# All five engines' call orders of a fused attention and MLP kernel written anew

### Which function is being tuned?

```python
for t in range(S):                       # B, H, S, D = 4, 8, 768, 48
    cur = np.einsum('bhd,bhe->bhde', u[None] * kt, vt)
    y[:, :, t] = np.einsum('bhd,bhde->bhe', rt, state + cur)
    state = wt[:, :, :, None] * state + np.einsum('bhd,bhe->bhde', kt, vt)
# y -> x: (3072, 384)
h = x @ w_in                             # 384 -> 1024
solu = h * softmax(h)
ln = (solu - mu) / np.sqrt(var + 1e-06) * g_ln
x = ln @ w_out                           # 1024 -> 384
out = np.maximum(x @ w_in2, 0.0) ** 2 @ w_out2   # 384 -> 2048 -> 384
```

### Which lines change?

A pair such as (20, 24) holds the places of the two halves (or of the two token tiles). The entries of turn 1, and of the first of the two rows that repeat for the later turns, cut:

```diff
 PE_AT = [
...
-    {"level": ((1, 0), (4, 6), (10, 12), (11, 13), (15, 14), (16, 17)), "bonus": (5, 3), "k_natural": 19, "output": 22, "state": 26, "read_state": 21,
-     "hidden1": ((2, 7), (8, 9)), "ln": (18, 20), "narrow": (23, 24, 25)},
...
-    {"level": ((1, 2), (6, 11), (10, 14), (16, 15), (23, 22), (24, 25)), "bonus": (5, 7), "k_natural": 31, "output": 34, "state": 38, "read_state":
-     33, "hidden1": ((4, 9), (18, 19)), "ln": (27, 35), "narrow": (39, 41, 42), "up": (3, 8, 12, 21, 26, 29, 32, 37), "down": (0, 13, 17, 20, 28, 30,
-     36, 40)},
...
+    {"level": ((3, 0), (7, 2), (9, 10), (12, 11), (13, 16), (15, 17)), "bonus": (4, 14), "k_natural": 18, "output": 22, "state": 26, "read_state":
+     21, "hidden1": ((1, 5), (6, 8)), "ln": (19, 20), "narrow": (23, 24, 25)},
...
+    {"level": ((4, 5), (8, 6), (13, 15), (14, 16), (23, 22), (25, 24)), "bonus": (3, 7), "k_natural": 31, "output": 35, "state": 38, "read_state":
+     33, "hidden1": ((0, 10), (18, 19)), "ln": (26, 34), "narrow": (39, 41, 42), "up": (1, 9, 11, 20, 27, 29, 32, 37), "down": (2, 12, 17, 21, 28,
+     30, 36, 40)},
...
 DVE_AT = [
...
-    {"bonus": (1, 0), "carry": ((3, 2), (6, 5), (10, 8), (16, 11), (20, 24), (34, 33)), "w_products": 4, "scores": ((13, 14), (15, 17), (21, 22), (26,
-     25), (27, 30)), "output": 37, "state": 42, "x_low": 40, "max": (12, 18), "gate": (19, 28), "variance": (23, 31), "normalise": (29, 32), "ln_low":
-     (35, 36), "y_low": 41, "piece": {6: 7, 7: 9, 8: 38, 9: 39}},
...
+    {"bonus": (0, 1), "carry": ((2, 3), (6, 5), (9, 8), (11, 13), (16, 17), (30, 34)), "w_products": 4, "scores": ((12, 21), (18, 23), (20, 25),
+     (22, 26), (24, 28)), "output": 37, "state": 41, "x_low": 40, "max": (14, 15), "gate": (19, 29), "variance": (27, 31), "normalise": (32, 33),
+     "ln_low": (35, 36), "y_low": 42, "piece": {6: 7, 7: 10, 8: 38, 9: 39}},
...
 ACT_AT = [
...
-    {"side": ((0, 1), (12, 13), (15, 22)), "right": ((3, 4), (7, 6), (9, 8), (14, 10), (18, 19)), "place": (20, 24), "level5": (21, 25), "k_natural":
-     27, "output": 29, "x_high": 34, "exp": (11, 16), "squares": (17, 23), "ln_high": (26, 28), "narrow": (31, 35, 36), "y_high": 37, "repack": 32,
-     "piece": {6: 2, 7: 5, 8: 30, 9: 33}},
...
+    {"repack": 31, "side": ((8, 2), (11, 13), (18, 20)), "right": ((3, 4), (6, 5), (7, 9), (10, 12), (16, 17)), "place": (21, 23), "level5": (22,
+     25), "k_natural": 26, "output": 29, "x_high": 35, "exp": (14, 15), "squares": (19, 24), "ln_high": (27, 28), "narrow": (32, 34, 36), "y_high":
+     37, "piece": {6: 0, 7: 1, 8: 30, 9: 33}},
...
```

More of the change, by code:

```diff
@@ L50 @@
 SP_AT = [
[L51 to L56, removed]
@@ new lines @@
+    {"load_w": 7, "load_odd": 10, "load_k": 12, "repack": 11, "load_r": 1, "load_v": 16, "keep": {23: 3}, "load_w2": {17: 0, 18: 2, 20: 4, 19: 5,
+     21: 6, 22: 8, 23: 9, 25: 13, 24: 14, 26: 15}},
+    {"load_w": 8, "load_odd": 13, "load_k": 11, "repack": 10, "load_r": 3, "load_v": 9, "store": 12, "load_w2": {4: 0, 3: 1, 5: 2, 6: 4, 7: 5, 8:
+     6, 9: 7, 10: 14}},
+    {"load_w": 5, "load_odd": 7, "load_k": 10, "repack": 8, "load_r": 9, "load_v": 13, "load_w2": {11: 0, 12: 1, 13: 2, 14: 3, 15: 4, 16: 6, 17:
+     11, 18: 12}},
@@ L71 @@
[L71 to L76, removed]
@@ new lines @@
+    {"level": ((3, 0), (7, 2), (9, 10), (12, 11), (13, 16), (15, 17)), "bonus": (4, 14), "k_natural": 18, "output": 22, "state": 26, "read_state":
+     21, "hidden1": ((1, 5), (6, 8)), "ln": (19, 20), "narrow": (23, 24, 25)},
+    {"level": ((1, 5), (11, 7), (16, 21), (17, 22), (23, 26), (24, 27)), "bonus": (3, 12), "k_natural": 31, "output": 34, "state": 37,
+     "read_state": 33, "hidden1": ((0, 6), (14, 15)), "ln": (30, 35), "narrow": (38, 39, 40), "up": (2, 4, 8, 13, 18, 25, 28, 36), "down": (41, 9,
+     10, 19, 20, 29, 32, 42)},
@@ new lines @@
+    {"level": ((3, 8), (5, 9), (12, 13), (15, 14), (22, 21), (23, 24)), "bonus": (4, 10), "k_natural": 31, "output": 35, "state": 39,
+     "read_state": 33, "hidden1": ((1, 6), (17, 18)), "ln": (29, 34), "narrow": (37, 40, 41), "up": (2, 7, 11, 19, 25, 27, 30, 38), "down": (0, 16,
+     20, 26, 28, 32, 36, 42)},
+    {"level": ((7, 1), (8, 3), (13, 9), (15, 14), (22, 21), (24, 23)), "bonus": (0, 2), "k_natural": 31, "output": 35, "state": 38, "read_state":
+     34, "hidden1": ((5, 6), (18, 19)), "ln": (30, 36), "narrow": (39, 40, 41), "up": (4, 10, 17, 20, 25, 28, 32, 37), "down": (11, 12, 16, 26, 27,
+     29, 33, 42)},
@@ new lines @@
+    {"level": ((4, 5), (8, 6), (13, 15), (14, 16), (23, 22), (25, 24)), "bonus": (3, 7), "k_natural": 31, "output": 35, "state": 38, "read_state":
+     33, "hidden1": ((0, 10), (18, 19)), "ln": (26, 34), "narrow": (39, 41, 42), "up": (1, 9, 11, 20, 27, 29, 32, 37), "down": (2, 12, 17, 21, 28,
+     30, 36, 40)},
+    {"level": ((3, 2), (6, 7), (12, 11), (13, 14), (21, 20), (23, 22)), "bonus": (5, 4), "k_natural": 31, "output": 35, "state": 39, "read_state":
+     33, "hidden1": ((1, 8), (17, 18)), "ln": (30, 34), "narrow": (37, 38, 41), "up": (0, 9, 15, 19, 25, 28, 32, 40), "down": (10, 16, 24, 26, 27,
+     29, 36, 42)},
@@ L90 @@
[L90 to L101, removed]
@@ L102 @@
-    {"bonus": (2, 0), "carry": ((3, 1), (6, 5), (9, 8), (19, 13), (24, 18), (34, 30)), "w_products": 4, "scores": ((7, 10), (11, 12), (20, 17), (23,
-     21), (28, 29)), "output": 40, "state": 45, "x_low": 46, "max": (14, 26), "gate": (16, 31), "variance": (25, 35), "normalise": (32, 36), "ln_low":
-     (39, 41), "square": (15, 22, 27, 33, 37, 38, 42, 43), "y_low": 44},
+    {"bonus": (0, 2), "carry": ((1, 3), (5, 6), (8, 9), (10, 12), (14, 16), (26, 15)), "w_products": 4, "scores": ((11, 17), (13, 19), (18, 21),
+     (20, 22), (23, 24)), "output": 31, "state": 33, "x_low": 34, "piece": {0: 25, 1: 27, 2: 28, 3: 29, 4: 30, 5: 32}, "masks": 7},
@@ new lines @@
+    {"bonus": (0, 1), "carry": ((2, 3), (6, 5), (9, 8), (11, 13), (16, 17), (30, 34)), "w_products": 4, "scores": ((12, 21), (18, 23), (20, 25),
+     (22, 26), (24, 28)), "output": 37, "state": 41, "x_low": 40, "max": (14, 15), "gate": (19, 29), "variance": (27, 31), "normalise": (32, 33),
+     "ln_low": (35, 36), "y_low": 42, "piece": {6: 7, 7: 10, 8: 38, 9: 39}},
+    {"bonus": (0, 1), "carry": ((2, 3), (6, 7), (12, 10), (16, 17), (20, 29), (43, 42)), "w_products": 4, "scores": ((15, 25), (18, 27), (23, 31),
+     (26, 34), (32, 36)), "output": 46, "state": 49, "x_low": 51, "max": (9, 24), "gate": (14, 33), "variance": (28, 39), "normalise": (38, 41),
+     "ln_low": (44, 47), "square": (8, 11, 21, 22, 37, 40, 48, 50), "y_low": 52, "piece": {10: 5, 11: 13, 12: 19, 13: 30, 14: 35, 15: 45}},
@@ new lines @@
+    {"bonus": (2, 0), "carry": ((4, 3), (7, 9), (11, 12), (18, 22), (27, 29), (40, 31)), "w_products": 6, "scores": ((8, 14), (15, 16), (19, 21),
+     (25, 26), (35, 33)), "output": 49, "state": 52, "x_low": 53, "max": (13, 28), "gate": (20, 39), "variance": (34, 43), "normalise": (36, 44),
+     "ln_low": (45, 47), "square": (17, 23, 30, 38, 42, 46, 50, 51), "piece": {16: 1, 17: 5, 18: 10, 19: 24, 20: 32, 21: 37, 22: 41, 23: 48}},
+    {"bonus": (0, 1), "carry": ((2, 3), (11, 5), (12, 8), (17, 10), (25, 20), (35, 26)), "w_products": 4, "scores": ((14, 6), (15, 9), (22, 18),
+     (24, 23), (29, 30)), "output": 40, "state": 44, "x_low": 42, "max": (13, 28), "gate": (19, 32), "variance": (27, 37), "normalise": (34, 38),
+     "ln_low": (39, 41), "square": (7, 16, 21, 31, 33, 36, 43, 45), "y_low": 46},
@@ new lines @@
+    {"bonus": (0, 1), "carry": ((2, 3), (6, 5), (14, 11), (19, 17), (24, 23), (37, 36)), "w_products": 4, "scores": ((7, 10), (12, 13), (20, 28),
+     (26, 29), (31, 32)), "output": 43, "state": 44, "x_low": 46, "max": (15, 25), "gate": (18, 30), "variance": (22, 33), "normalise": (27, 35),
+     "ln_low": (40, 41), "square": (9, 16, 21, 34, 38, 39, 42, 45), "take_block": 8},
+    {"bonus": (2, 0), "carry": ((3, 1), (5, 6), (10, 9), (15, 12), (20, 16), (37, 34)), "w_products": 4, "scores": ((11, 8), (13, 14), (21, 22),
+     (23, 24), (27, 29)), "output": 41, "state": 44, "x_low": 45, "max": (17, 26), "gate": (18, 30), "variance": (25, 35), "normalise": (32, 36),
+     "ln_low": (39, 40), "square": (7, 19, 28, 31, 33, 38, 42, 43), "y_low": 46},
@@ L112 @@
-    {"side": ((0, 5), (14, 20), (23, 29)), "right": ((3, 4), (9, 7), (15, 12), (18, 21), (22, 27)), "place": (28, 33), "level5": (31, 34),
-     "k_natural": 36, "output": 39, "x_high": 42, "exp": (10, 24), "squares": (16, 32), "ln_high": (35, 40), "narrow": (41, 43, 45), "relu": (1, 8,
-     13, 17, 25, 30, 38, 44), "y_high": 46, "piece": {10: 2, 11: 6, 12: 11, 13: 19, 14: 26, 15: 37}},
-    {"side": ((1, 3), (13, 11), (17, 20)), "right": ((4, 2), (8, 9), (14, 12), (16, 19), (24, 25)), "place": (30, 29), "level5": (31, 36),
-     "k_natural": 39, "output": 41, "x_high": 43, "exp": (15, 28), "squares": (21, 34), "ln_high": (37, 42), "narrow": (45, 46, 47), "relu": (7, 10,
```

(39 more changed lines are left out.)

29 lines of the change are left out of this document (7 added, 22 removed).

### What does the profiler show before the change?

How to read it: one execution, slowest core, us unless ns; L and a number is a source line. 1 busy time by engine, 2 the same in 40 slices (tenths; PEclk the granted TensorE clock), 3 DMA queues, 4 the chain that set the end, 5 groups by cost and what they waited for, 6 DMA issues and landing times.

```text
span 793.5 us, 25802 instructions
## 1 busy us (share of the span) xinstructions
PE 749.8 (95%) x10624; PEld 634.6 (80%) x10624; DVE 494.6 (62%) x1075; ACT 445.3 (56%) x967; POOL 158.0 (20%) x242
## 2 busy tenths in 40 slices
PE   2669989999999999999999999999999999999997
PEld 2549778778897888888788888788888788888886
DVE  6795986866658657647747646755746852543333
ACT  5786875765656736644745645664664672433322
POOL 5342240231321312211312120321320310000000
PEclk9988999999999999999999999999999999999999
DMA  6606725945543560632542543534354333344652
GB/s 177 216 23 196 257 71 198 331 185 198 192 147 121 194 220 34 241 138 89 201 163 90 179 161 127 200 112 143 103 193 146 120 121 126 119 159 143 212 192 91
DMA packets 34021, 125.54 MB, mean 158 GB/s; under 512 B 5104, under 2 KB 10608, under 8 KB 33904
## 3 DMA queue, kind: packets, MB, share of 16 engines
q1 hardware_dynamic: 33264, 123.13, 44.4%
q10 hardware_dynamic: 640, 0.75, 0.4%
HBM read 105.39 MB, written 17.30 MB: 155 GB/s over the span
## 4 chain that ended last, share of the span: by engine, by line
PE 81%; DMA 6%; DVE 5%; ACT 4%; issue 3%; SPq 2%; DVEq 0%; ACTq 0%
PE hid L667 24%; PE acc L684 23%; PE flex L648 11%; PE flex L617 10%; PE flex L547 4%; PE flex L631 3%; DMA w<-split_w 2%; PE flex L587 2%; PE flex L574 2%; PE flex L562 1%; ACT att L1056 1%; ACT r_right L1056 1%; PE flex L598 1%; SPq L405 1%; DVE r_t L839 1%
## 5 line engine op out<-in xcount | busy, mean ns | idle before, releaser
L667 PE MATMUL hid<-y_hi,w 128*128 128x512 f32 (+1 forms) x624 | 202.6, 382 | 1.6 <-DMA w<-split_w 0.8
L684 PE MATMUL acc<-g_hi,w 128*128 128x512 f32 (+1 forms) x624 | 199.9, 380 | 1.9 <-DVE g_lo L928 1.3
L1291 POOL TENSOR_TENSOR k_t<-k_t,w_up 128x256 f32<-128x256 f32 x120 | 86.2, 734 | 296.0 <-PE flex L547 253.6
L924 DVE TENSOR_TENSOR act<-act 128x512 f32<-128x512 f32 (+1 forms) x104 | 70.0, 673 | 113.4 <-ACT g_hi L1056 113.2
L667 PEld LDWEIGHTS hid<-y_hi,w 128*128 128x128 f32 x624 | 115.0, 188 | 25.2 <-DMA w<-split_w 2.2
L684 PEld LDWEIGHTS acc<-g_hi,w 128*128 128x128 f32 x624 | 114.9, 188 | 24.3 <-issue 2.1
L1056 ACT ACTIVATE r_right<-r_t 64x256 f32<-64x256 f32 x240 | 100.1, 417 | 34.9 <-DVE r_t L839 31.8
L667 PE MATMUL hid<-y_lo,w 128*128 128x512 f32 (+1 forms) x312 | 116.7, 374 | 0.0
L684 PE MATMUL acc<-g_lo,w 128*128 128x512 f32 (+1 forms) x312 | 116.7, 374 | 0.0
L1056 ACT ACTIVATE act<-hid 128x512 f32<-128x512 f32 (+1 forms) x104 | 58.6, 564 | 97.7 <-PE hid L667 97.2
L648 PE MATMUL flex<-ln_hi,out_hi 128*128 128x256 f32 x288 | 81.6, 283 | 0.0
(11 more groups left out here) (114 smaller groups left out, 1200.3 us busy)
## 6 DMA issues: line engine op xcount, KB each, us to landing
w<-split_w SPq DMA_DIRECT2D x88, 768.0 KB, 4.5
split_w<-w SPq DMA_DIRECT2D x16, 768.0 KB, 6.0
r_t<-in_rT SPq DMA_DIRECT2D x11, 512.0 KB, 6.7
w_t<-in_wT SPq DMA_DIRECT2D x11, 512.0 KB, 5.2
k_t<-in_kT SPq DMA_DIRECT2D x11, 512.0 KB, 6.4
v_n<-in_vN SPq DMA_DIRECT2D x12, 384.0 KB, 3.9
out<-o_stage SPq DMA_DIRECT2D x5, 768.0 KB, 4.3
o_stage<-in_w2in SPq DMA_DIRECT2D x16, 192.0 KB, 3.7
```

The source lines that it names most:

```text
L667: last = mm(hid[:, cols], w2[:, step % RING, w, k * P:(k + 1) * P], y[:, k, cols], start=n == 0, stop=n == len(terms) - 1)
L684: last = mm(acc[:, d, cols], w2[:, step % RING, w, rows], gx[:, step % 2, cols], start=j == 0 and n == 0, stop=j == final and n == 2, skip ...
L924: e.tensor_tensor(act[:, step % 2, cols], act[:, step % 2, cols], act[:, step % 2, cols], ALU.mult).then_inc(g_ready, 1)
L1291: e.tensor_tensor(halves(k_t[K_BUF[l + 1]][:, half(h)], l)[:, :, 0, :], left, right_w, ALU.mult).then_inc(k_ready[h], 1)
```

### How long did it take before?

| | before |
|---|---|
| median of three runs | 792.49 us |
| span of the profiled execution | 793.5 us |
| PE busy | 749.8 us (95%) |
| DVE busy | 494.6 us (62%) |
| ACT busy | 445.3 us (56%) |
| POOL busy | 158.0 us (20%) |

### Faster or slower?

Slower: a run takes 0.88% more time than it did.

The new order is slower. The median is 802.32 us over ten runs (797.83 to 806.62); ten runs of the kernel before in the same comparison have a median of 794.97 us. The ratio is 1.0088 (95% interval 1.0063 to 1.0113), which is 7.0 us of 794.97. The profiled execution of the new kernel spans 798.4 us, 4.9 us more than the old one's 793.5 us. It is one of the shorter of its ten runs, so its trace shows less of the loss than the median holds.

The account below looks back on a forecast made before the run. TensorE was taken to bound the kernel from 229 us, leaving the first 120 us to move: 2.5 us for waits and 1.5 us for the clock make 4 us, 792.5 - 4 = 788.5 us, range 780 to 796 us.

Parts of the forecast that it names:

- TensorE bounds the kernel from 229 us on at full clock: From 229 us: TensorE busy 59.40 of 60 us and 60.91 of 61 us, so the new order wins almost nothing.
- Both carries of level 4 ahead of the gate: Turn 1, 48 to 60 us: VectorE's earlier carries bring ScalarE's copies and level 5 earlier, 2.5 us less waiting.
- the waits of 3.5, 3.3 and 2.8 us: TensorE's waits for r_right and k_t from ScalarE: 3.5 and 3.3 us at level 5, 2.8 us at an earlier level.
- A shorter pause: Behind turn 1's levels: less work at clock 0.50, at most half of 5.07 us comes back; 1.5 us taken.
- The last block is fixed: From 729 us the last block runs in a fixed order that no table touches.
- The strongest way to the other side: Turns 0 to 2: moved scores or loads make new waits of some 4 us, or lengthen the pause; slower 0.18.
- the 797 us of this case: Time if new waits arise in turns 0 to 2 or the pause lengthens; repeated 0.8 us waits in eight turns counted.

### Why was the prediction wrong?

The prediction was 788.5 us, 4 us faster, with a range from 780 to 796 us; the measured ratio is 1.0088, 7.0 us slower, at 802.32 us. Of the 13.8 us between forecast and median 2.5 us is the base: the forecast started from 792.49 us, three runs, where ten have 794.97 us. **The main cause is TensorE's instruction stream in the later turns.** With only the later turns new the kernel lost 4.2 us. With only the first three new it lost 3.2 us, and there the trace shows another cause: the k transposes wait for att from ScalarE, 6.7 us in the first 120 us instead of 2.6 us. The stream comes in packets of 256 instructions, and the new order puts long runs of small products, which use up instructions fastest, where a packet is due. In the old kernel's trace the idle time at packet edges is 3.95 us in five stops, the longest 1.20 us; in the new one's it is 7.70 us in five stops, the longest 3.37 us, and that one puts the clock at half for 6.83 us, 2.6 us more. This one stop with its half clock, 6.0 us, is more than the 4.9 us between the two profiled executions. Every stop of 1 us or more put down to issue behind 100 us, in the traces of the old kernel and ten others, ends at the same place within a packet, whatever the operation, and in no trace does the instruction there start less than 1.20 us after the packet that is due has landed. With 72 products added ahead of the first one, which nothing reads (288 instructions by the trace, so that every packet edge falls 32 instructions earlier in the work), the old order, otherwise as it was, took 1.0099 of its time, and the new order 1.0213. With the run of small products ahead of the longest stop taken apart, that stop and its half clock were gone, and the ratio was 1.0059 (1.0032 to 1.0085), where 1.004 had been expected.

Step by step:

- *TensorE bounds the kernel from 229 us on at full clock, so the new order can change almost nothing there.* This step failed, both ways. The old trace has 1.25 us of idle time of TensorE from 229 to 535 us, and the new one's wins 2.5 us there, so a busy TensorE was not one that could go no faster; and much more could be lost: with only the later turns in the new order the kernel was 1.0053 (1.0031 to 1.0076), 4.2 us slower, though its trace runs 4.6 us faster than the old one between 156 and 536 us. The order of the calls of a full engine decides how its small products are bunched. The old profile had the hint: TensorE's waits put down to "issue", five of them 0.5 to 1.2 us long from 114 to 247 us, and 85 packets of the instruction queue. The prediction made nothing of them.
- *Both carries of level 4 ahead of the gate make level 5 come earlier, worth 2.5 us.* The first half was right: turn 1's waits at level 5 fell from 5.3 to 1.25 us and its level 5 ended 1.9 us earlier (1.8 us with turn 1 alone new). The gain of 2.5 us failed: it bought nothing, since the next wait ended later. The k transposes stand right behind and need att; in turn 1 they waited 3.6 us, where the old order had no such wait. The size also rested on a misreading: the waits of 3.5, 3.3 and 2.8 us that were put to the end of turn 1's levels are sums over 120 us, and of their 9.6 us only 5.3 us lie there; the 2.8 us and 1.5 us more are in turn 0. The prediction said that the scores and gates would come later and that the turn cannot be shorter than VectorE's and ScalarE's work, and still booked the 2.5 us. In the old order the first MLP's transposes filled TensorE while ScalarE finished att; in the new one VectorE normalises the first tile only at 61.55 us, where it did at 58.02 us, so there is nothing to fill it with. With turn 1 alone new the kernel was 1.0023 (0.9998 to 1.0049): no gain, and a loss only at the edge of what can be measured.
- *A shorter pause gives back up to half of the work at the low clock, 1.5 us.* This failed. The pause moved and did not shorten, and the half-clock stretch there was 13.65 us instead of 10.24 us. It varies from one kernel's trace to the next, but it is 6.83 or 10.24 us in all five with the old turn 1 and 10.24 or 13.65 us in all six with the new one.
- *The last block is fixed.* Right: from the first down product behind the last block change to the end it takes 65.9 us in both traces.
- *The strongest way to the other side: moved scores or loads make new waits of 4 us in turns 0 to 2.* The start did lose, 3.2 us with only its three turns new (1.004, 1.0006 to 1.0074). The larger part came another way, from stops in the instruction stream in the later turns, which this sentence did not have. The range went up to 796 us and so left out the 797 us of this case, and the probability of slower, 0.18, was too low.

The transfers are not the cause. With loads of one sixteenth of the second MLP's weights the same stop was still there, 1.75 us instead of 3.02 and 3.37 us, in one trace of each kernel, and the gap between the two orders 5.4 us instead of 7.0 us, which their intervals do not tell apart; that they lengthen the stop is likely and not shown.

What stays open: only one execution of each kernel was traced, and the stops differ from one to the next (the stop at instruction 5057 was 1.17, 2.60 and 2.80 us in three kernels with the same later turns). The stops account for the difference of the two traces; how much of the 7.0 us of the medians they make is not measured directly. Taking apart the run that made the longest gave back 2.3 us with overlapping intervals, while it added waits for ScalarE and VectorE and cost 2.9 us between 156 and 536 us of its trace. The start varies as well: with the same three turns new unit 2's state product ended 1.7, 2.5, 3.0 and 5.6 us behind the old trace in four kernels, and the runs with the start alone new fell into two groups, near 797 and near 803 us, for an unknown reason. Which of turn 1 and turn 2 makes the last part of the start's 3.2 us was not settled either.

### What carries over to other kernels?

Where one engine is full and mixes large and very small instructions, look at its idle time put down to "issue" and at the packets of its instruction queue before calling its stretch fixed: a run of 256 small-product instructions takes TensorE 1.5 us, while the packets that ended the stops needed 0.9 to 1.3 us to move and 1.2 to 1.5 us more until the engine went on, and the half clock behind a stop of 3.4 us cost 2.6 us more. Large products between blocks of small ones take such a stop away, at a price of their own (2.9 us against 5.0 us here), so measure both. Expect any added or removed instruction ahead to move every later edge, and count in the trace how many instructions a call really makes: 72 added products were 288 instructions here. And when a wait on a chain is shortened, find the wait that ends next before booking the gain.

### What did the runs show that was not expected?

- Packet edges can be worth about 1% of the time: 288 instructions that nothing needs, put where TensorE waits in any case, cost the old order 7.9 us by its ratio of 1.0099, and its trace shows no lag left from them at 118 us.
- The clock's record in these traces has two levels only, 1.00 and 0.50, which fits the Trainium skill (TensorE: Matmul & The Clock Gate, What's actually happening), where they are 2.4 and 1.2 GHz. Of the nine stops of 2.2 us or more at packet edges seven were followed by 3.41 or 6.83 us at half clock and two (2.60 and 2.73 us) were not; of the shorter ones, one of 1.74 us was.
- VectorE was busy 17.1 us longer (511.7 against 494.6 us) with the same 1,075 instructions, and 511 to 514 us in every trace with the new later turns against 494 to 499 us in every one with the old. Two of its groups, new kernel, then old:

```profile
L839 DVE TENSOR_TENSOR r_t<-r_t,w_up 128x256 f32<-128x256 f32 x118 | 56.3, 495 | 6.4 <-ACT r_right L1056 6.4
L900 DVE TENSOR_SCALAR solu<-solu,stats 128x1024 f32<-128x1024 f32 x24 | 25.1, 1046 | 7.7 <-POOL stats L1326 7.3
...
L839 DVE TENSOR_TENSOR r_t<-r_t,w_up 128x256 f32<-128x256 f32 x118 | 50.7, 448 | 13.0 <-ACT r_right L1056 13.0
L900 DVE TENSOR_SCALAR solu<-solu,stats 128x1024 f32<-128x1024 f32 x24 | 20.6, 860 | 6.2 <-POOL stats L1326 6.2
```

The cause was not looked for. TensorE's waits for VectorE behind 240 us are under 2 us in either trace, so it costs little there.
